# Level matmuls of a chunked recurrence: another order, and the 64-key blocks in two pieces of 32 keys

## The edit

The three loops of the level matmuls run pair, block, head, instead of block, pair, head, and so do those of the 8-key strips. The block of 64 keys is made by two matmuls of 32 keys each, with the same 64 queries as moving data. In each call 4 matmuls become 8; the remaining 40 keep their operands.

```diff
                 for e, (h, m) in enumerate(LEVELS):
-                    for x in range(m):
-                        for q, a in ((0, 0), (0, 1), (1, 0), (1, 1)):
-                            p = 2 * j + q
-                            rows = slice(HOFF * a, HOFF * a + HD)
-                            ins = nc.tensor.matmul(
-                                a_ps[2 * h * x:2 * h * x + h, a, C * q + 2 * h * x + h:C * q + 2 * h * x + 2 * h],
-                                e_rk[rows, par, e, 1, p, h * x:h * x + h], e_rk[rows, par, e, 0, p, h * x:h * x + h],
-                                start=True, stop=True)
-                for x in range(4):
-                    block = slice(32 * x, 32 * x + 32)
-                    for q, a in ((0, 0), (0, 1), (1, 0), (1, 1)):
+                    k = min(h, 32)
+                    for q in range(2):
                         p = 2 * j + q
+                        for x, lo in ((x, lo) for x in range(m) for lo in range(0, h, k)):
+                            for a in range(2):
+                                rows = slice(HOFF * a, HOFF * a + HD)
+                                at = 2 * h * x + lo
+                                ins = nc.tensor.matmul(
+                                    a_ps[at:at + k, a, C * q + 2 * h * x + h:C * q + 2 * h * x + 2 * h],
+                                    e_rk[rows, par, e, 1, p, h * x + lo:h * x + lo + k],
+                                    e_rk[rows, par, e, 0, p, h * x:h * x + h], start=True, stop=True)
+                for q in range(2):
+                    p = 2 * j + q
+                    for x, a in ((x, a) for x in range(4) for a in range(2)):
+                        block = slice(32 * x, 32 * x + 32)
                         rows = slice(HOFF * a, HOFF * a + HD)
```

## The computation

```python
for t in range(S):
    cur = einsum('bhd,bhe->bhde', u[None] * kt, vt)
    y[:, :, t] = einsum('bhd,bhde->bhe', rt, state + cur)
    state = wt[:, :, :, None] * state + einsum('bhd,bhe->bhde', kt, vt)
x = y.transpose(0, 2, 1, 3).reshape(B * S, H * D)
x = elu(x @ moe_w_in) @ moe_w_out
return silu(x @ moe2_w_in) @ moe2_w_out
```

## Baseline

| | us |
|---|---|
| time, median of 3 runs | 1024.99 (1024.93 to 1025.68) |
| the profiled execution | 1025.68 |
| its span | 1023.5 |
| PE (TensorE matmul) busy | 973.3 (95%) |
| PEld (weight load) busy | 782.6 (76%) |
| DVE (VectorE) busy | 561.2 (55%) |
| ACT (ScalarE) busy | 512.7 (50%) |
| PE's share of the chain that ended last | 88% |

### One profiled run, no edit

The page is one execution under the profiler, slowest core; times in us unless marked ns, Lnnn a source line. Parts: engine busy times, 40 slices in busy tenths (PEclk is TensorE's granted clock), DMA queues, the critical chain, the costliest instruction groups (busy, mean ns, idle before and its releaser), DMA issues.

```text
span 1023.5 us, 23908 instructions
## 1 busy us (share of the span) xinstructions
PE 973.3 (95%) x8960; PEld 782.6 (76%) x8960; DVE 561.2 (55%) x1055; ACT 512.7 (50%) x1430; POOL 213.9 (21%) x158
## 2 busy tenths in 40 slices
PE   5467799999999999999999999999999999999998
PEld 3244678787878778787878888888888888888887
DVE  6972777787677778767643334333343343433432
ACT  4367465665566566656665446443232233332422
POOL 3660652424414151441000002430000000000000
PEclk9698799999999999999999999999999999999999
DMA  9653333332335333233301302311001010010000
GB/s 294 166 130 80 100 86 91 76 120 44 93 91 135 87 80 121 43 93 74 84 9 40 108 16 78 109 62 62 1 20 42 0 61 0 0 61 0 31 1 31
DMA packets 66626, 72.23 MB, mean 71 GB/s; under 512 B 32608, under 2 KB 47328, under 8 KB 65120
## 3 DMA queue, kind: packets, MB, share of 16 engines
q1 hardware_dynamic: 52240, 57.83, 20.0%
q10 hardware_dynamic: 14288, 13.07, 4.5%
HBM read 55.93 MB, written 14.94 MB: 69 GB/s over the span
## 4 chain that ended last, share of the span: by engine, by line
PE 88%; DVE 4%; ACT 4%; DMA 2%; issue 1%; SPq 1%; ACTq 0%; DVEq 0%
PE acc_ps L925 14%; PE h_ps L907 13%; PE h_ps L909 13%; PE h_ps L908 13%; PE acc_ps L929 13%; PE acc_ps L927 12%; PE a_ps L837 4%; PE a_ps L876 2%; PE a_ps L881 2%; DVE rk L508 1%; PE a_ps L847 1%; ACT a_sb L659 1%; PE a_ps L861 1%; PE a_ps L830 1%; DMA xn<-x_dram 1%
## 5 line engine op out<-in xcount | busy, mean ns | idle before, releaser
L571 DVE TENSOR_TENSOR g_lo<-h_ps,g_hi 128x512 fp32r<-128x512 f32 x192 | 132.4, 689 | 188.1 <-ACT g_hi L741 188.1
L925 PE MATMUL acc_ps<-g_hi,wout_hi 128*128 128x512 f32 x576 | 233.4, 405 | 0.0
L907 PE MATMUL h_ps<-x_hi,win_hi 128*128 128x512 f32 x576 | 226.1, 393 | 5.6 <-DVE x_lo L551 5.6
L741 ACT CAST g_hi<-h_ps 128x512 fp32r<-128x512 f32 x192 | 112.8, 587 | 226.5 <-PE acc_ps L929 210.0
L909 PE MATMUL h_ps<-x_hi,win_lo 128*128 128x512 f32 x576 | 225.6, 392 | 0.0
L908 PE MATMUL h_ps<-x_lo,win_hi 128*128 128x512 f32 x576 | 225.5, 391 | 0.0
L929 PE MATMUL acc_ps<-g_hi,wout_lo 128*128 128x512 f32 x576 | 224.8, 390 | 0.0
L927 PE MATMUL acc_ps<-g_lo,wout_hi 128*128 128x512 f32 x576 | 224.4, 390 | 0.0
L907 PEld LDWEIGHTS h_ps<-x_hi,win_hi 128*128 128x128 f32 x576 | 108.9, 189 | 29.8 <-issue 7.1
L925 PEld LDWEIGHTS acc_ps<-g_hi,wout_hi 128*128 128x128 f32 x576 | 108.0, 187 | 28.1 <-issue 5.6
L561 DVE SCALAR_TENSOR_TENSOR h_ps<-h_ps,g 128x512 f32<-128x512 f32 x96 | 67.0, 698 | 110.9 <-ACT g L736 110.8
(11 more groups left out here) (89 smaller groups left out, 978.7 us busy)
## 6 DMA issues: line engine op xcount, KB each, us to landing
nat<-nat_dram SPq DMA_DIRECT2D x10, 1152.0 KB, 6.9
rk<-dt_dram SPq DMA_DIRECT2D x48, 192.0 KB, 4.2
a_sb<-coef_dram SPq DMA_DIRECT2D x384, 2.0 KB
stage<-wt_dram SPq DMA_DIRECT2D x16, 384.0 KB, 3.2
wb<-dt_dram SPq DMA_DIRECT2D x48, 96.0 KB, 3.7
v_sb<-v_dram SPq DMA_DIRECT2D x24, 192.0 KB, 3.6
x_dram<-yt ACTq DMA_DIRECT2D x96, 48.0 KB, 1.7
z_dram<-ys SPq DMA_DIRECT2D x6, 768.0 KB, 4.2
```

The lines of the kernel that those rows point to most:

```text
L571: nc.vector.tensor_tensor(g_lo[:, f % 2], h_ps[f % 2][:], g_hi[:, f % 2].bitcast(F32), ALU.subtract).then_inc(S["g_lo_ready"], 1)
L741: nc.scalar.copy(g_hi[:, f % 2], h_ps[f % 2][:]).then_inc(S["g_hi_ready"], 1)
L907: nc.tensor.matmul(h_ps[f % 2][:], win_hi[:, p, c, cols], x_hi[:, c], start=(c == 0), stop=False)
L925: nc.tensor.matmul(acc_ps[m][:], wout_hi[:, f // 2, f % 2, cols], g_hi[:, f % 2], start=(f == 0), stop=False)
```

## On the chip

Faster: a run takes 0.62% less time than it did.

| | before | after |
|---|---|---|
| time, median (5 runs each) | 1025.04 us (1024.93 to 1025.68) | 1018.48 us (1016.51 to 1022.10) |
| ratio | | 0.9938, 95% interval 0.9924 to 0.9952 |
| the profiled execution | 1025.68 us | 1016.51 us |
| its span | 1023.5 us | 1014.4 us |
| start of the first `down` matmul | 125.1 us | 122.1 us |

The profile after has 768 instructions more (24676 against 23908), and each of PE and PEld has 384 records more (9344 against 8960), yet PE is busy 963.1 us instead of 973.3. The share of the chain that PE holds went from 88% to 91%: nothing else took the place of the time that went.

A forecast was written before the change was run, and what follows sets the result against it. TensorE was taken to bound the feed-forward loops, with 38 of 48 `multiply` calls counting. Block saving 0.15 us plus order 0.05 us gave 0.20 us x 38 = 7.6 us, to 1017.5 us, range 1009 to 1024.5.

The forecast's parts named there:

- That each nanosecond of a call counts in the loops: Feed-forward loops, 38 calls between `up` and `down` matmuls: TensorE busy 199.67 of 200 us, so call time enters end time.
- The 64-key block, 0.44 us to 0.29, a saving of 0.15 us: Level matmuls of `multiply`: 8 records costing about 0.44 us become 16 costing 0.29 us, saving 0.15 us a call.
- The 55 ns a record: 64-key blocks at 305.0: about 1.8 starts per 0.1 us, so 55 ns each, from six records of mean 230 ns.
- The drain: 64-key block: part of its 0.44 us is a drain when the array goes from 64 to 32 columns; not sized separately.
- 18 were assumed: The 16 records replacing the 64-key block's 8: 18 ns each, between the narrow ones' 8 ns and half of 55.
- The new order, 0.05 us: Remaining 80 records of a call: the new order may give 0.05 us more.
- The sum, 0.20 us a call times 38: Calls between `up` and `down` matmuls: 0.20 us saved in each of 38, together 7.6 us, to 1017.5 us.
- The ten calls ahead of the loops as worth nothing, as TensorE waits for others there: Ten of 48 `multiply` calls, before the feed-forward loops: TensorE waits for others, so only the other 38 were counted.
- The strongest way to the other side: 64-key blocks: only row halves overlap, 8 more records of 10 ns, 3 us more, 1028 us; chance of slower 0.09.

## Afterwards

### Why the prediction was right, and where its terms were off

The prediction said 1017.5 us (1009 to 1024.5), faster; the kernel takes 1018.48 us instead of 1025.04, a ratio of 0.9938 (0.9924 to 0.9952).

The main cause is that a pause of TensorE went away, which stood where its matmuls change from 64 to 32 columns of weights. Before, each call of `multiply` had a gap of 148 ns between the last matmul of the 64-key block (64 columns of weights) and the first of the 32-key blocks (32 columns), in which TensorE started nothing and waited for no engine. With the block made as two pieces of 32 keys, in the old order (the pieces alone), the gap is 23 ns, the call 1098 ns instead of 1244, and the kernel takes 1017.95 us, no more than with the whole change. With the new order and the block left whole (the order alone), the gap stays at 148 ns and the kernel takes 1022.73 us. With the block sizes in the order 32, 64, 16 keys on the kernel before, which adds one change of form and no work, a second gap of 122 ns appears and the kernel takes 1030.14 us. The Trainium skill names it in "TensorEngine Tiling (Array Packing)", section Tiling Modes: "Changing tiling mode (not just tile) drains the TensorE". The traces agree as to the pause, and put it here at 122 to 148 ns; that the matmuls in flight run out in it, as the word "drains" says, they cannot show, since the profile models where matmuls end. Between the 32-key and the 16-key blocks no such gap is seen: before, the first 16-key matmul starts 2 ns ahead of the last 32-key one.

Point by point:

- **That each nanosecond of a call counts in the loops**: right. TensorE is busy 199.70 of 200 us there after the change too, and from the first to the last `down` matmul the profiled executions go from 894.3 to 888.2 us.
- **The 64-key block, 0.44 us to 0.29, a saving of 0.15 us**: the saving is right for the call (146 ns with the pieces alone, while the block's own step goes from 378 to 247, by 131), the two sizes are not, and that their difference fits is in part luck. The 55 ns a record were worked out from the six records in the slice from 305.00 to 305.10 us, as if they were spread over 330 ns, the slice and one duration. But the record of the first of them starts at 304.89 us, 213 ns ahead of the slice's end, which makes 36 ns a record; over the whole block they start 230 / 7 = 33 ns apart. The drain, which the prediction named as a part of its 0.44 us, lies behind that slice, from 305.12 to 305.26 us, and is the other 148 ns of the 378. So a rate that was too high stood in for a gap that had not been read; the starts of the records tell the two apart. The 16 records of the pieces take 247 ns to the next level, 15 ns each, where 18 were assumed.
- **The new order, 0.05 us**: 60 ns, with the order alone. It is made of -51 on the 32-key level, +21 on the 16-key level and -30 on the 8-key strips, so sending neighbours to more parts of the array did not help everywhere, and why is open.
- **The sum, 0.20 us a call times 38**: 208 ns in each of 37 calls (the first of the 38 starts before the first `down` matmul), which is 7.7 us. The loops became only 6.1 us shorter; the other 1.6 us are lost in the feed-forward matmuls between the calls, most of it just behind a call. The 17 steps from the first `down` matmul after a call take 4027 ns after and 3993 before. The new order of the matmuls is not needed for this: with the block sizes as 32, 64, 16 keys it is 4027 as well (there nearly all of it is won back ahead of the next call: the loops grow by 3.5 us, the calls by 3.4), with the order alone 3992, with the pieces alone 3985. What makes these `down` and `up` matmuls slower was not tried and stays open. It is why the whole change (888.2 us in the loops) is hardly better than the pieces alone (888.6 us), though its call is 62 ns shorter: of the 2.4 us that this is in 37 calls, 2.0 are lost between them.
- **The ten calls ahead of the loops as worth nothing, as TensorE waits for others there**: this step failed as far as the traces go. In the chain of waits before the first `down` matmul, the level matmuls hold 8.1% of 125 us before and 6.4% of 122 us after. Their ten calls, each from first to last level record, add up to these sums, beside the start of the first `down` matmul:

```
                        ten calls, us   first down matmul, us
order 32, 64, 16 keys       13.7              126.5
before                      12.9              125.1
order alone                 11.5              123.0
pieces alone                10.8              122.7
order and pieces            10.3              122.1
```

  The two go together, but there is one profile of each kernel, and single runs of one kernel differ by several us (1016.51 to 1022.10 after the change, 1021.79 to 1027.71 in 16 runs of before). The two profiles differ by 3.1 us at this point, while the medians (6.6 us apart, of which the loops of the profiles explain 6.1) leave only 0.5 us. So these calls probably give something, and how much, from 0.5 to 3 us, is not settled.
- **The strongest way to the other side (only the two row halves overlap, each 64-key block pays 8 records of 10 ns more, 1028 us)**: did not come about. The 8 added records cost no time: 225 ns from first to last with 16 of them, 230 with 8.

Two misses (1.6 us lost between the calls, 0.5 to 3 us gained ahead of the loops) work against each other, so the time agrees better than the terms do.

### What to carry to other kernels

Before small matmuls are counted or made fewer, count how often their shape on the array changes: where the columns of weights go from 64 to 32 in one busy stretch, cutting the wide matmul into pieces of the narrower form doubled its instructions here and still saved 146 ns a call. In a profile such a drain hides inside one merged row of a line; windows of 0.05 us on the weight loads show it as a slice with none or hardly any, while no other engine is named as the one waited for. The form changes that remain can be looked at in the same way: in this kernel the way from the transposes into the levels still has 188 ns between starts, and the way out to the `down` matmuls 109. How much of these could be saved, no run here shows.

### What was not expected of the hardware

- Twice as many matmuls with half the columns of weights took the same time (16 records in 225 ns against 8 in 230), with the same 64 moving columns each. After the change, in the new order, they start in groups of four, some 7 ns apart within a group; the second group comes 81 ns behind the first, the next two 57 ns behind the one ahead of them. There the first 32-key matmul starts 63 ns ahead of the last 64-key one, although the program has it later.
- A drain does not cost its whole length. The added gap of 122 ns made the call only 92 ns longer, since the 16-key level then took 213 ns instead of 279 (and the strips 34 ns more): what waits behind a drain catches up in part.
- Large matmuls right behind a stretch of small ones can be slower for some steps: after the change the second to eleventh step behind a call last up to 240 ns instead of the usual 227, before it only the second to seventh, up to 236, at a granted clock of 1.00 in both; the reason stays open.
